# Two of eight PSUM copies of transposed probabilities per head pair go from VectorE to ScalarE

## Chip, cores and metric

The kernel runs on one core of a Trainium2 chip. The metric is the device time of one execution in microseconds.

## The reference

Block-causal attention (4 batches x 8 heads, 576 positions, head size 64, blocks of 64), then two feed-forward layers over 2304 tokens of width 512, all in float32.

```python
scores = scale * np.matmul(q, k.transpose(0, 1, 3, 2))
scores = np.where(block_i >= block_j, scores, -1000000000.0)
scores = scores - np.max(scores, axis=-1, keepdims=True)
attn = np.exp(scores)
attn = attn / (np.sum(attn, axis=-1, keepdims=True) + 1e-09)
out = np.matmul(attn, v)
...
h = x @ w_in                          # layer 1, 512 -> 2048 -> 512
x = (h * np.tanh(log1p(exp(h)))) @ w_out
...
xn = x / rms * rms_g                  # layer 2, 512 -> 1536 -> 512
g = xn @ w_gate
out = (g / (1 + np.exp(-g)) * (xn @ w_val)) @ w_out2
```

## The kernel before

The 32 heads are worked off as 16 pairs, then the feed-forward layers run in six phases. In a pair the queries fall into five tiles, handled as four items in the order tile 3, tile 2, tiles 1 and 0, tile 4 (the last 64 queries of both heads together). For an item TensorE writes scores to PSUM (tiles 3, 2 and 1 in three passes over high and low parts from the second pair on), VectorE takes the row maxima, ScalarE the exponentials, TensorE transposes the probabilities to PSUM, an engine copies them to SBUF, and TensorE multiplies them with the values. Eight such copies are made per pair, all by VectorE: two each for tiles 3, 2 and 4 and one each for tiles 1 and 0. Transposed probabilities, queries and keys of the next pair go through three PSUM banks in a ring, so that a transpose has to wait until the bank's previous content was copied out. ScalarE also copies the next pair's queries and keys (two copies each), between the exponentials of its second and third item. Every engine's queue is in order; semaphores join them.

Of the kernel before, what the change touches and what calls it, by code (L numbers as in the profile page):

```python
# [15 lines left out]
ACT = mybir.ActivationFunctionType  # L16
# [5 lines left out]
P = 128  # L22
# [3 lines left out]
PAIRS = HEADS // 2  # L26
# [75 lines left out]
def need(eng, sem, value):  # L102

    if value > 0:
        eng.wait_ge(sem, value)
# [7 lines left out]
def build(nc, q, k, v, w_in, w_out, w_gate, w_val, w_out2, rms_g, out):  # L113
# [8 lines left out]
    with ctx:  # L122
# [3 lines left out]
        def sem(name):  # L126
            return ctx.enter_context(nc.semaphore(name))
# [18 lines left out]
        pT4 = sb("pT4", [P, 5, P], at=attn)  # L146
        pT2 = sb("pT2", [P, 2, 3, P], at=attn)
# [61 lines left out]
        def ring(g, use):  # L209
            return 4 + (USES * g + use) % 3  # L210
# [26 lines left out]
        norm_done = sem("norm_done")  # L237
        pT_ps = sem("pT_ps")
        pT_out = sem("pT_out")
        r_stored = sem("r_stored")  # L240
        r_in = sem("r_in")
        x_summed = sem("x_summed")
# [82 lines left out]
        def _(sp):  # L325
# [15 lines left out]
                sp.dma_start(x_dram[g, :, 0:512], xT[:]).then_inc(x_stored, 16)  # L341

            def store_inverses(g):
                sp.wait_ge(pT_out, 8 * g + 8)
                sp.dma_start(r_dram, pT4[64:72, 4]).then_inc(r_stored, 16)

            def load_inverses(g):
# [36 lines left out]
            def load_wo(s, f):  # L384

                t = tiles(s) + f
                need(sp, wo_low, t - 2)
                if t < 3:
                    sp.wait_ge(pT_out, 8 * PAIRS)
                w = w_out if s < LAYER1 else w_out2  # L390
                sp.dma_start(wo_raw[:, t % 3], w[f * P:(f + 1) * P, :]).then_inc(wo_in[t % 3], 16)

# [175 lines left out]
        def _(act):  # L568
# [24 lines left out]
            def keys_out(g):  # L593
# [3 lines left out]
                    copied = act.activation(kHL[g % 2][:, 0, 0:512], ps[:, ring(g - 1, KEYS)], ACT.Copy)  # L597
                copied.then_inc(k_out, 1)

            queries_out(0)  # L600
            keys_out(0)
            for g in range(PAIRS):
                exp_item(g, 0)
                exp_item(g, 1)
                if g + 1 < PAIRS:
                    queries_out(g + 1)
                    keys_out(g + 1)
                exp_item(g, 2)
                exp_item(g, 3)

            def guess_both(q):
                act.wait_ge(ms_eps, q + 1)
# [49 lines left out]
            def seed_u2(n):  # L662
                s, l = phase(n)
                act.wait_ge(p1_done, n + 1)
                if n == 1:
                    act.wait_ge(pT_out, 8 * PAIRS)
                    act.wait_ge(x_last, PAIRS)
                if l == 0 and s:
                    act.wait_ge(o_dve, evacuated(s - 1) + 1)
                elif s >= LAYER1 and l % 2 and l > 1:  # L670
                    act.wait_ge(u_done, silus(n - 2, 2))
                elif s > LAYER1 and l == 1:
                    act.wait_ge(u_done, silus(n - 2, 2))
                act.activation(ps[:, bank_of(n, 1), 0:N], ps[:, bank_of(n, 0), 0:N], ACT.Copy).then_inc(seeded, 1)  # L674
# [144 lines left out]
        def _(dve):  # L819
# [75 lines left out]
            for g in range(PAIRS + 1):  # L895
                cur, last, more = g < PAIRS, g >= 1, g + 1 < PAIRS
                if last:
                    invert_sums(g - 1)
                if cur:
                    row_max(g, 0)  # L900
                if last:
                    probT_out(g - 1, 2, pT1[:], ring(g, PT1), 0)
                    probT_out(g - 1, 2, pT0[:], ring(g, PT0), 1)
                    normalise_last(g - 1)
                if cur:
                    row_max(g, 1)
                if last:
                    probT_out(g - 1, 3, pT4[:, 0:4], ring(g, PT4A), 0)
                    if more:

                        dve.wait_ge(tail_ps, g + 2)

                    need(dve, r_stored, 16 * (g - 1))
                    probT_out(g - 1, 3, pT4[:, 4:5], ring(g, PT4B), 1)
                if more:
                    tails_out(g + 1)
                if last:
                    x_out(g - 1)
                if cur:
                    row_max(g, 2)  # L920
                if last:
                    x_last_out(g - 1)
                if cur:
                    probT_out(g, 0, pT3[:, 0], ring(g, PT3A), 0)
                    probT_out(g, 0, pT3[:, 1], ring(g, PT3B), 1)
                    row_max(g, 3)
                    probT_out(g, 1, pT2[:, 0], ring(g, PT2A), 0)
                    probT_out(g, 1, pT2[:, 1], ring(g, PT2B), 1)

            def block_low(s, i):  # L930
# [206 lines left out]
        def _(pe):  # L1137
# [96 lines left out]
            def first_product(n):  # L1234

                s, l = phase(n)
                pe.wait_ge(w_low1, n + 1)
                pe.wait_ge(op_low, 4 * s + 1)
                if n < 2:
                    pe.wait_ge(exp_done, 4 * PAIRS - 1 + n)  # L1240
                elif l < 2:
                    pe.wait_ge((o_act, o_dve)[l], evacuated(s - 1) + 1 + l)
                elif s < LAYER1:
                    pe.wait_ge(mish_done, mished(n - 2, 1))
                else:
                    pe.wait_ge((silu_done, u_done)[n % 2], silus(n - 2, 1))
                if n == 1:
                    pe.wait_ge(pT_out, 8 * PAIRS)
                    pe.wait_ge(x_last, PAIRS)
                if n < 2:  # L1250

                    pe.matmul(ps[:, bank_of(n, 1), 0:N], wHL[n][:, A11, 0, 0:P], alternate(xb0[:, 0, 0]), start=True, stop=True)
                multiply(n, bank_of(n, 0), A11, low(xb0), True).then_inc(p1_done, 1)
# [117 lines left out]
            keys(0)  # L1371
            for g in range(PAIRS + 1):
                cur, last, more = g < PAIRS, g >= 1, g + 1 < PAIRS
                n = 8 * (g - 1)

                if cur:
                    scores(g, 0)
                if last:
                    pe.wait_ge(pT_out, n + 4)
                    pv(g - 1, 2).then_inc(pv_done, 1)  # L1380
                    pe.wait_ge(exp_done, 4 * g - 1)
                    probT(g - 1, 1, 0, ring(g, PT1), 0)
                    probT(g - 1, 1, 1, ring(g, PT1), 256).then_inc(pT_ps, 1)
                    probT(g - 1, 0, 0, ring(g, PT0), 0)
                    probT(g - 1, 0, 1, ring(g, PT0), 128).then_inc(pT_ps, 1)

                if cur:
                    scores(g, 1)
                else:
                    first_product(0)  # L1390
                if last:
                    pe.wait_ge(pT_out, n + 6)
                    pv(g - 1, 1)
                    pv(g - 1, 0).then_inc(pv_done, 1)
                    pe.wait_ge(norm_done, g)
                    for j in range(4):
                        tr = pe.transpose(ps[:, ring(g, PT4A), P * j:P * j + P], prob4[:, P * j:P * j + P], ident[:])  # L1397
                    tr.then_inc(pT_ps, 1)
                    pe.transpose(ps[:, ring(g, PT4B), 0:P], prob4[:, 512:640], ident[:]).then_inc(pT_ps, 1)
                if more:  # L1400
                    pe.wait_ge(tail_out, g + 1)
                    tails(g + 1)
                    need(pe, pT_out, n + 6)
                    queries(g + 1)

                if cur:
                    scores(g, 2)
                else:
                    fifth_product(0)
                if more:  # L1410
                    need(pe, pT_out, n + 7)
                    keys(g + 1)
                    pe.wait_ge(tail_out, g + 2)
                if last:
                    pe.wait_ge(pT_out, n + 8)
                    pv_last(g - 1)
                if cur:
                    pe.wait_ge(exp_done, 4 * g + 1)
                    if more:
                        pe.wait_ge(q_out, g + 2)  # L1420
                    probT(g, 3, 0, ring(g, PT3A), 0).then_inc(pT_ps, 1)
                    if more:
                        pe.wait_ge(k_out, g + 2)
                    probT(g, 3, 1, ring(g, PT3B), 0).then_inc(pT_ps, 1)

                if cur:
                    scores(g, 3)
                    need(pe, x_summed, g)
                    pe.wait_ge(v_in[g % 2], 48 * (g // 2 + 1))
                    pe.wait_ge(pT_out, n + 10)  # L1430
                    pv(g, 3).then_inc(pv_done, 1)
                    need(pe, x_last, g)
                    pe.wait_ge(exp_done, 4 * g + 2)
                    probT(g, 2, 0, ring(g, PT2A), 0).then_inc(pT_ps, 1)
                    probT(g, 2, 1, ring(g, PT2B), 0).then_inc(pT_ps, 1)
# [26 lines left out]
```

## Time and profile before

| | before |
|---|---|
| time, median of 3 (lowest to highest) | 966.7 us (966.28 to 966.87) |
| the profiled execution, its time and its span | 965.43 us, span 963.6 us |
| TensorE matmul busy | 937.4 us (97%) |
| VectorE busy | 664.5 us (69%) |
| ScalarE busy | 548.7 us (57%) |
| GpSimd busy | 332.5 us (35%) |
| granted TensorE clock | 0.999 of full speed |
| chain that ended last | PE 80%, DVE 9%, ACT 4%, issue 3% |
| L874, copies of transposed probabilities, VectorE | 128 copies, 67.3 us |
| L582, exponentials of tiles 3 to 0, ScalarE | 128, 66.1 us |

Busy times are sums over the span; PE is TensorE, DVE VectorE, ACT ScalarE, POOL GpSimd. The chain is the work that ended last, followed back from the end of the execution; "issue" is time in which an engine waited for nothing that the profile shows.

### The profile page before, as it was taken

To read this page: it belongs to the slowest core of one execution; us is meant where nothing else is said; L and a number is where in the kernel's file an instruction comes from. 1 tells how busy PE (TensorE), PEld (TensorE's weight loads), DVE (VectorE), ACT (ScalarE), POOL (GpSimd) and SP (SyncE) were. 2 spreads that over 40 slices of the span, in tenths; PEclk is the share of its full clock that TensorE was granted. 3 is DMA by queue.
4 is the path that set the end of the run, shared out by engine and by line. 5 is a ranking of instruction groups with operands and counts; after the bars stand their busy time and mean duration, and the time that the engine had idled before them with its cause. 6 is when DMAs were issued, how large, how long until landed. Compare 5 with 4: busy or idle time off the path is not lost.

```text
span 963.6 us, 17717 instructions
## 1 busy us (share of the span) xinstructions
PE 937.4 (97%) x6472; PEld 863.1 (90%) x6472; DVE 664.5 (69%) x998; ACT 548.7 (57%) x1009; POOL 332.5 (35%) x340
## 2 busy tenths in 40 slices
PE   7999999989999999999999999999999999999997
PEld 5766777669999999999999999998899988999986
DVE  5888888885747466474767648877778768686543
ACT  4555555546744476445866457656567555665432
POOL 1366545765610055001550015650045620255100
PEclk9999999999999999999999999999999999999999
DMA  5364646427222263113521244232163321423022
GB/s 123 89 167 107 157 114 151 116 79 212 81 63 66 90 184 99 55 56 128 160 84 56 55 146 128 88 99 56 54 198 89 89 66 45 131 80 99 20 66 66
DMA packets 157892, 96.64 MB, mean 100 GB/s; under 512 B 65265, under 2 KB 141169, under 8 KB 157809
## 3 DMA queue, kind: packets, MB, share of 16 engines
q1 hardware_dynamic: 156464, 94.96, 34.3%
q8 instruction: 54, 0.88, 0.4%
q10 hardware_dynamic: 1344, 0.56, 0.2%
q14 instruction: 30, 0.24, 0.1%
HBM read 81.27 MB, written 14.22 MB: 99 GB/s over the span
## 4 chain that ended last, share of the span: by engine, by line
PE 80%; DVE 9%; ACT 4%; issue 3%; DMA 2%; POOL 1%; SPq 0%; ACTq 0%; DVEq 0%
PE ps L1224 34%; PE ps L1336 18%; PE ps L1348 12%; PE ps L1208 4%; PE ps L1201 4%; DVE pT L874 2%; PE ps L1176 2%; PE ps L1190 2%; DVE wHL L944 1%; PE ps L1215 1%; DMA wop<-in_moe_w_in 1%; ACT wHL L636 1%; PE ps L1397 1%; PE ps L1158 1%; DVE rowsum_eps L851 1%
## 5 line engine op out<-in xcount | busy, mean ns | idle before, releaser
L1224 PE MATMUL ps<-xt,wHL 128*128 128x384 f32 x1440 | 255.1, 326 | 0.8 <-ACT u L686 0.8
L1224 PEld LDWEIGHTS ps<-xt,wHL 128*128 128x128 f32 x1440 | 237.0, 189 | 1.2 <-ACT u L686 1.1
L479 POOL TENSOR_TENSOR wop<-wop 128x256 f32<-128x256 f32 x60 | 56.0, 933 | 464.7 <-DMA wop<-in_moe_w_val 225.3
L1224 PE MATMUL ps<-xb,wHL 128*128 128x384 f32 x1080 | 199.0, 327 | 2.4 <-DVE col L1016 2.1
L1336 PE MATMUL ps<-uHL,wo 128*128 128x384 f32 x1152 | 189.2, 326 | 0.3 <-DVE uHL L1050 0.2
L1336 PEld LDWEIGHTS ps<-uHL,wo 128*128 128x128 f32 x1152 | 187.2, 189 | 1.4 <-issue 0.9
L1224 PEld LDWEIGHTS ps<-xb,wHL 128*128 128x128 f32 x1080 | 178.7, 189 | 5.9 <-DVE col L1016 5.6
L1050 DVE TENSOR_TENSOR uHL<-u,uHL 128x768 fp32r<-128x768 f32 x84 | 80.3, 956 | 101.0 <-ACT uHL L734 101.0
L734 ACT ACTIVATE uHL<-u 128x768 fp32r<-128x768 f32 x84 | 70.6, 840 | 136.9 <-PE ps L1336 75.0
L1348 PE MATMUL ps<-wo,uHL 128*128 128x512 f32 x648 | 141.5, 379 | 0.3 <-DVE uHL L1050 0.3
L1348 PEld LDWEIGHTS ps<-wo,uHL 128*128 128x128 f32 x648 | 122.0, 189 | 18.4 <-DVE uHL L1050 1.5
L582 ACT ACTIVATE prob<-ps,negmax 128x512 f32<-128x512 f32 (+3 forms) x128 | 66.1, 533 | 67.4 <-DVE negmax L845 67.4
L874 DVE COPY pT<-ps 128x512 f32<-128x512 f32 (+3 forms) x128 | 67.3, 567 | 20.0 <-PE ps L1201 19.0
L1022 DVE TENSOR_TENSOR col<-ps,u 128x384 f32<-128x384 f32 x60 | 33.4, 556 | 62.7 <-PE ps L1224 62.7
L636 ACT ACTIVATE wHL<-wop 128x1280 fp32r<-128x1280 f32 x59 | 74.7, 1266 | 3.2 <-POOL wop L482 3.2
L674 ACT ACTIVATE ps<-ps 128x384 f32<-128x384 f32 x60 | 28.5, 476 | 71.3 <-PE ps L1224 70.8
L944 DVE TENSOR_TENSOR wHL<-wop,wHL 128x768 fp32r<-128x768 f32 x59 | 69.0, 1169 | 0.0
L949 DVE TENSOR_TENSOR wHL<-wop,wHL 128x512 fp32r<-128x512 f32 x59 | 59.3, 1005 | 9.0 <-ACT wHL L642 9.0
L482 POOL TENSOR_TENSOR wop<-wop 128x256 f32<-128x256 f32 x60 | 62.2, 1036 | 0.0
L481 POOL TENSOR_TENSOR wop<-wop 128x256 f32<-128x256 f32 x60 | 60.5, 1008 | 4.7
L1056 DVE TENSOR_TENSOR wo<-wo_raw,wo 128x512 fp32r<-128x512 f32 x84 | 59.0, 703 | 0.7 <-ACT wo L744 0.7
L939 DVE TENSOR_TENSOR wHL<-wop,wHL 128x512 fp32r<-128x512 f32 x59 | 42.6, 722 | 18.6 <-ACT wHL L636 18.5
(126 smaller groups left out, 1213.4 us busy)
## 6 DMA issues: line engine op xcount, KB each, us to landing
wo_raw<-in_moe_w_out SPq DMA_DIRECT2D x84, 256.0 KB, 2.8
wop<-in_moe_w_in SPq DMA_DIRECT2D x48, 256.0 KB, 3.2
wop<-in_moe_w_gate SPq DMA_DIRECT2D x36, 256.0 KB, 3.3
wop<-in_moe_w_val SPq DMA_DIRECT2D x36, 256.0 KB, 3.2
xr<-x_scratch SPq DMA_DIRECT2D x12, 384.0 KB, 5.2
x_scratch<-x2sb SPq DMA_DIRECT2D x6, 768.0 KB, 3.3
xr<-x_scratch SPq DMA_DIRECT2D x6, 768.0 KB, 7.4
out_x<-osb SPq DMA_DIRECT2D x17, 256.0 KB, 3.1
```

Of the source, the lines that this page charges most:

```text
L481: pool.tensor_tensor(w[:, 3], w[:, 2], w[:, 0], ALU.subtract).then_inc(w_sum, 1)
L482: pool.tensor_tensor(w[:, 4], w[:, 0], w[:, 5], ALU.subtract).then_inc(w_sum, 1)
L582: e = act.activation(prob[t][:, p], ps[:, 2 * (i % 2) + p, c0:c0 + WIDTH[t]], ACT.Exp, bias=negmax[:, st:st + 1], accum_out=rowsum[:, st:s ...
L636: act.activation(wHL[n % 2][:, 0:5, 0], wop[n % 2][:, 0:5], ACT.Copy).then_inc(w_high1, 1)
L734: act.activation(uHL[t % 2][:, 0], u[:, f].rearrange("p c n -> p (c n)"), ACT.Copy).then_inc(uH_done, 1)
L874: dve.tensor_copy(dst, src).then_inc(pT_out, 1)
L944: dve.tensor_tensor(wHL[n % 2][:, S1:S3 + 1, 1], wop[n % 2][:, 2:5], wHL[n % 2][:, S1:S3 + 1, 0].bitcast(F32), ALU.subtract).then_inc(w_lo ...
L949: dve.tensor_tensor(wHL[n % 2][:, A22:S4 + 1, 1], wop[n % 2][:, 6:8], wHL[n % 2][:, A22:S4 + 1, 0].bitcast(F32), ALU.subtract).then_inc(w_ ...
L1050: dve.tensor_tensor(uHL[t % 2][:, 1], u[:, f].rearrange("p c n -> p (c n)"), uHL[t % 2][:, 0].bitcast(F32), ALU.subtract).then_inc(uL_done, 1)
L1224: mm = pe.matmul(ps[:, bank, 0:N], wHL[n % 2][:, k, b, i * P:(i + 1) * P], alternate(x[:, a, i]), start=start and i == 0 and m == 0, stop= ...
L1336: mm = pe.matmul(ps[:, bank, 0:N], wo[t % 3][:, b, d * P:(d + 1) * P], alternate(uHL[t % 2][:, a, c * N:(c + 1) * N]), start=f == 0 and m ...
L1348: mm = pe.matmul(ps[:, OUT_BANK[i]], uHL[t % 2][:, a, i * P:(i + 1) * P], alternate(wo[t % 3][:, b]), start=f == 0 and m == 0, stop=f == F ...
```

## The change

The first copy of tile 4 (pT4, 128x512) and the first of tile 2 (pT2, 128x384) are made by ScalarE and signal a new semaphore, pT_act. On ScalarE the copy of tile 4 of the pair before stands between the exponentials of the first and the second item, the copy of tile 2 behind those of the fourth. VectorE makes six copies per pair, and the waits on its counter are renumbered.

```diff
--- before.py
+++ after.py
@@ -237,6 +237,7 @@
         norm_done = sem("norm_done")
         pT_ps = sem("pT_ps")
         pT_out = sem("pT_out")
+        pT_act = sem("pT_act")
         r_stored = sem("r_stored")
         r_in = sem("r_in")
         x_summed = sem("x_summed")
@@ -341,7 +342,7 @@
                 sp.dma_start(x_dram[g, :, 0:512], xT[:]).then_inc(x_stored, 16)
 
             def store_inverses(g):
-                sp.wait_ge(pT_out, 8 * g + 8)
+                sp.wait_ge(pT_out, 6 * g + 6)
                 sp.dma_start(r_dram, pT4[64:72, 4]).then_inc(r_stored, 16)
 
             def load_inverses(g):
@@ -386,7 +387,7 @@
                 t = tiles(s) + f
                 need(sp, wo_low, t - 2)
                 if t < 3:
-                    sp.wait_ge(pT_out, 8 * PAIRS)
+                    sp.wait_ge(pT_out, 6 * PAIRS)
                 w = w_out if s < LAYER1 else w_out2
                 sp.dma_start(wo_raw[:, t % 3], w[f * P:(f + 1) * P, :]).then_inc(wo_in[t % 3], 16)
 
@@ -597,16 +598,26 @@
                     copied = act.activation(kHL[g % 2][:, 0, 0:512], ps[:, ring(g - 1, KEYS)], ACT.Copy)
                 copied.then_inc(k_out, 1)
 
+            def probT_out(g, i, dst, bank):
+
+                act.wait_ge(pT_ps, 2 * (4 * g + i) + 1)
+                src = ps[:, bank, 0:P * dst.shape[1]].rearrange("p (a b) -> p a b", b=P)
+                act.activation(dst, src, ACT.Copy).then_inc(pT_act, 1)
+
             queries_out(0)
             keys_out(0)
             for g in range(PAIRS):
                 exp_item(g, 0)
+                if g:
+                    probT_out(g - 1, 3, pT4[:, 0:4], ring(g, PT4A))
                 exp_item(g, 1)
                 if g + 1 < PAIRS:
                     queries_out(g + 1)
                     keys_out(g + 1)
                 exp_item(g, 2)
                 exp_item(g, 3)
+                probT_out(g, 1, pT2[:, 0], ring(g, PT2A))
+            probT_out(PAIRS - 1, 3, pT4[:, 0:4], ring(PAIRS, PT4A))
 
             def guess_both(q):
                 act.wait_ge(ms_eps, q + 1)
@@ -663,7 +674,7 @@
                 s, l = phase(n)
                 act.wait_ge(p1_done, n + 1)
                 if n == 1:
-                    act.wait_ge(pT_out, 8 * PAIRS)
+                    act.wait_ge(pT_out, 6 * PAIRS)
                     act.wait_ge(x_last, PAIRS)
                 if l == 0 and s:
                     act.wait_ge(o_dve, evacuated(s - 1) + 1)
@@ -905,7 +916,6 @@
                 if cur:
                     row_max(g, 1)
                 if last:
-                    probT_out(g - 1, 3, pT4[:, 0:4], ring(g, PT4A), 0)
                     if more:
 
                         dve.wait_ge(tail_ps, g + 2)
@@ -924,7 +934,6 @@
                     probT_out(g, 0, pT3[:, 0], ring(g, PT3A), 0)
                     probT_out(g, 0, pT3[:, 1], ring(g, PT3B), 1)
                     row_max(g, 3)
-                    probT_out(g, 1, pT2[:, 0], ring(g, PT2A), 0)
                     probT_out(g, 1, pT2[:, 1], ring(g, PT2B), 1)
 
             def block_low(s, i):
@@ -1245,7 +1254,8 @@
                 else:
                     pe.wait_ge((silu_done, u_done)[n % 2], silus(n - 2, 1))
                 if n == 1:
-                    pe.wait_ge(pT_out, 8 * PAIRS)
+                    pe.wait_ge(pT_out, 6 * PAIRS)
+                    pe.wait_ge(pT_act, 2 * PAIRS)
                     pe.wait_ge(x_last, PAIRS)
                 if n < 2:
 
@@ -1371,12 +1381,13 @@
             keys(0)
             for g in range(PAIRS + 1):
                 cur, last, more = g < PAIRS, g >= 1, g + 1 < PAIRS
-                n = 8 * (g - 1)
+                n = 6 * (g - 1)
 
                 if cur:
                     scores(g, 0)
                 if last:
-                    pe.wait_ge(pT_out, n + 4)
+                    pe.wait_ge(pT_out, n + 3)
+                    pe.wait_ge(pT_act, 2 * g - 1)
                     pv(g - 1, 2).then_inc(pv_done, 1)
                     pe.wait_ge(exp_done, 4 * g - 1)
                     probT(g - 1, 1, 0, ring(g, PT1), 0)
@@ -1389,7 +1400,7 @@
                 else:
                     first_product(0)
                 if last:
-                    pe.wait_ge(pT_out, n + 6)
+                    pe.wait_ge(pT_out, n + 5)
                     pv(g - 1, 1)
                     pv(g - 1, 0).then_inc(pv_done, 1)
                     pe.wait_ge(norm_done, g)
@@ -1400,7 +1411,7 @@
                 if more:
                     pe.wait_ge(tail_out, g + 1)
                     tails(g + 1)
-                    need(pe, pT_out, n + 6)
+                    need(pe, pT_out, n + 5)
                     queries(g + 1)
 
                 if cur:
@@ -1408,11 +1419,12 @@
                 else:
                     fifth_product(0)
                 if more:
-                    need(pe, pT_out, n + 7)
+                    need(pe, pT_act, 2 * g)
                     keys(g + 1)
                     pe.wait_ge(tail_out, g + 2)
                 if last:
-                    pe.wait_ge(pT_out, n + 8)
+                    pe.wait_ge(pT_out, n + 6)
+                    pe.wait_ge(pT_act, 2 * g)
                     pv_last(g - 1)
                 if cur:
                     pe.wait_ge(exp_done, 4 * g + 1)
@@ -1427,7 +1439,7 @@
                     scores(g, 3)
                     need(pe, x_summed, g)
                     pe.wait_ge(v_in[g % 2], 48 * (g // 2 + 1))
-                    pe.wait_ge(pT_out, n + 10)
+                    pe.wait_ge(pT_out, n + 8)
                     pv(g, 3).then_inc(pv_done, 1)
                     need(pe, x_last, g)
                     pe.wait_ge(exp_done, 4 * g + 2)
```

## Rows read from the trace of the kernel before

**Rows 1.** The timeline of VectorE, 31 to 43 us: start us, us, engine, line, operation.

```profile
30.54 1.02 DVE L874 COPY pT<-ps 128x384 f32<-128x384 f32 x2 [0.73 <-PE ps L1201]
...
34.92 0.95 DVE L845 TENSOR_REDUCE negmax<-ps 128x2 f32<-128x768 f32 x1
35.79 0.88 DVE L874 COPY pT<-ps 128x512 f32<-128x512 f32 x2
```

**Rows 2.** The timeline of ScalarE in the same stretch.

```profile
35.91 0.58 ACT L582 ACTIVATE prob<-ps,negmax 128x384 f32<-128x384 f32 x1 [1.42 <-DVE negmax L845]
...
38.03 0.60 ACT L595 ACTIVATE kT<-ps 128x512 f32<-128x512 f32 x1
38.52 0.59 ACT L597 ACTIVATE kHL<-ps 128x512 fp32r<-128x512 f32 x1
```

**Rows 3.** The timeline of TensorE in the same stretch.

```profile
35.07 0.65 PE L1397 MATMUL ps<-ident,prob 128*128 128x128 f32 x4
...
38.66 1.17 PE L1201 MATMUL ps<-ident,prob 128*128 128x128 f32 x8
```

## The prediction

> Where the change acts, the sixteen attention pairs, TensorE sets the pace: its queue is in order and is nearly always busy, so what counts is which signal reaches it last. One of them sits at zero slack. TensorE starts eight transposes at 38.66 us; the fifth, four steps of about 0.11 us on, at about 39.10 us, needs the key copies of ScalarE, and the last of those ends at 38.52 + 0.59 = 39.11 us [rows 2, 3]. From the second exponentials, at 35.91 us, to there ScalarE has no pause.
>
> The change puts a copy of 512 columns ahead of these exponentials. It can start only when the four transposes that begin at 35.07 us have ended, 0.65 us later, at 35.72 us; consecutive ScalarE copies of this width start 0.49 us apart (38.03 to 38.52 us). The exponentials then start at 35.75 + 0.49 = 36.24 us, not 35.91 us, and the key copies end 0.33 us late [rows 2, 3]. TensorE waits for that, and scores, probabilities and values after it shift by the same. This meets the fourteen pairs that have both the extra copy and a next pair's keys: 14 x 0.33 = 4.6 us.
>
> VectorE loses one 512-column copy, half of the 0.88 us group at 35.79 us or somewhat more, but behind it the engine only waits for TensorE sooner; that returns nothing [rows 1]. The other copy, half of the 1.02 us group at 30.54 us, now runs beside its twin, after the last exponentials. That frees VectorE about 0.1 us earlier ahead of the row maxima; undisturbed pairs don't need it, since TensorE was not waiting, and the few pairs where GpSimd holds VectorE up may return 0.1 us each, some 0.4 us in all [rows 1]. Sum: 966.7 + 4.6 - 0.4 = 970.9 us.
>
> The strongest way to the other side: if the key signal has slack that the modelled ends of TensorE hide, and the pairs held up by VectorE each win back the whole 0.5 us of a copy moved away, the time would be about 964 us.
>
> I predict 970.9 us, range 967.0 to 973.2 us; faster 0.11, within 0.2% 0.13, slower 0.76.

## The result and the profile after

The changed kernel is slower by about half a per cent.

| | before | changed |
|---|---|---|
| median of 5 (lowest to highest) | 966.7 us (965.0 to 968.9) | 971.4 us (970.32 to 972.4) |
| ratio, with its 95% interval | | 1.0047 (1.0029 to 1.0064) |
| profiled execution: span | 963.6 us | 968.6 us |

The page of the changed kernel, parts 1 and 4: each engine's busy time, and the chain that ended last.

```profile
span 968.6 us, 17736 instructions
PE 943.7 (97%) x6472; PEld 866.2 (89%) x6472; DVE 652.3 (67%) x966; ACT 561.9 (58%) x1041; POOL 332.8 (34%) x340
PE 75%; DVE 9%; ACT 9%; issue 3%; DMA 2%; POOL 1%; SPq 0%; ACTq 0%; DVEq 0%
```

VectorE lost 12.2 us of work (664.5 to 652.3), ScalarE gained 13.2 us (548.7 to 561.9). ScalarE's share of the chain went from 4% to 9%, TensorE's from 80% to 75%: more of the chain now runs over ScalarE.

The timeline of ScalarE in the changed kernel, for a pair like that of [rows 2] (L605 is the moved copy, L598 the last key copy, L596 the one before):

```profile
36.76 0.60 ACT L605 ACTIVATE pT<-ps 128x512 f32<-128x512 f32 x1 [1.27 <-PE ps L1408]
37.25 0.57 ACT L583 ACTIVATE prob<-ps,negmax 128x384 f32<-128x384 f32 x1
...
39.32 0.62 ACT L596 ACTIVATE kT<-ps 128x512 f32<-128x512 f32 x1
39.79 0.63 ACT L598 ACTIVATE kHL<-ps 128x512 fp32r<-128x512 f32 x1
```

The timeline of TensorE there, which answers to [rows 3] (L1408 transposes tile 4, L1210 tile 3, L1185 are the next scores):

```profile
36.06 0.66 PE L1408 MATMUL ps<-ident,prob 128*128 128x128 f32 x4
...
39.65 0.66 PE L1210 MATMUL ps<-ident,prob 128*128 128x128 f32 x4
40.48 0.66 PE L1210 MATMUL ps<-ident,prob 128*128 128x128 f32 x4 [0.17 <-ACT kHL L598]
41.06 1.19 PE L1185 MATMUL ps<-kT,qT 64*64 64x512 f32 x8
```

In the kernel before, the line that answers to the last of these was:

```profile
39.76 1.19 PE L1176 MATMUL ps<-kT,qT 64*64 64x512 f32 x8
```

The moved copy waits for tile 4's transposes (36.06 + 0.66 = 36.72 us) and starts at 36.76 us. The exponentials start 37.25 - 36.06 = 1.19 us after those transposes began, where it was 35.91 - 35.07 = 0.84 us. The key copies end at 39.79 + 0.63 = 40.42 us, and the second half of tile 3's transposes, one run of eight before, now starts apart, at 40.48 us. Before, the eight ran for 1.10 us to the next scores (38.66 to 39.76 us); now it is 41.06 - 39.65 = 1.41 us.

The chain of waits of the changed kernel, 34 to 48 us (start, length, what), passes through ScalarE from the moved copy to the keys:

```profile
36.12 0.61 PE ps L1408 x4
36.73 0.02 issue
36.76 0.60 ACT pT L605
37.35 1.12 ACT prob L583 x4
38.48 0.49 ACT qT L589
38.97 0.49 ACT qHL L591
39.45 0.49 ACT kT L596
39.94 0.49 ACT kHL L598
40.43 0.04 issue
40.48 0.66 PE ps L1210 x4
```

What TensorE waited for from 10 to 210 us (us in total, times, longest), first in the changed kernel, then the same wait before:

```profile
PE ps L1217 <- DVE pT L885: 4.7, 15, 1.2
...
PE ps L1210 <- ACT kHL L598: 2.5, 14, 0.3
```

```profile
PE ps L1201 <- ACT kHL L597: 0.3, 1, 0.3
```

Fourteen pairs are listed against one. The one, the first pair, waits in both kernels, so thirteen waits are new; with tile 4's copy moved alone, and in a second profile of the changed kernel, fourteen are. The one that is missing here falls where TensorE's clock was low (ninth distance, below). The total of 2.5 us is less than the loss, since the modelled ends of the transposes cover part of each wait: four of them are listed with 0.66 us, though all eight took 1.10 us before. The distance from pair to pair counts all of it. It is worked out from the starts of the row maxima of tile 4 (VectorE, once a pair). There are fifteen distances. Ten are alike within 0.02 us in each profile; the fifth, sixth, ninth, fourteenth and fifteenth are disturbed. The first fourteen distances hold one copy of a next pair's keys each; the fifteenth holds none. In the changed kernel the clock was at full speed (1.00) in every stretch of 4 us from 18 to 66 us, where four of the ten lie, so the 12.25 us are no matter of the clock.

| distance between pairs, us | ten alike | 5th | 6th | 9th | 14th | 15th | all 15 |
|---|---|---|---|---|---|---|---|
| before | 11.94 | 12.75 | 13.31 | 13.75 | 13.07 | 12.45 | 184.7 |
| changed | 12.25 | 13.11 | 12.25 | 15.33 | 13.42 | 13.94 | 190.5 |
| tile 4's copy moved alone | 12.25 | 13.11 | 13.63 | 14.06 | 13.40 | 13.92 | 190.6 |
| tile 2's copy moved alone | 11.93 | 12.79 | 11.93 | 13.74 | 13.09 | 12.46 | 183.4 |
| tile 4's copy behind the second exponentials | 12.40 | 13.27 | 12.40 | 14.22 | 13.57 | 14.01 | 191.5 |
| queries' first copy on VectorE | 11.94 | 12.62 | 13.13 | 15.16 | 12.92 | 12.27 | 185.5 |
| before, with an added copy that waits for nothing | 11.94 | 12.75 | 13.31 | 13.72 | 13.08 | 12.45 | 184.7 |
| changed kernel, profiled again | 12.25 | 13.12 | 12.24 | 14.06 | 13.42 | 13.89 | 189.2 |

### The profile page after: what moved, and what is told of

It reads as the page before. It is cut to its first block, busy times and chain, and to the rows that moved or that the text cites. A ratio compares the mean times of both kernels' runs of the same rounds, so it can differ in the third digit from the quotient of the medians.

```text
span 968.6 us, 17736 instructions
## 1 busy us (share of the span) xinstructions
PE 943.7 (97%) x6472; PEld 866.2 (89%) x6472; DVE 652.3 (67%) x966; ACT 561.9 (58%) x1041; POOL 332.8 (34%) x340
## 3 DMA queue, kind: packets, MB, share of 16 engines
HBM read 81.27 MB, written 14.22 MB: 99 GB/s over the span
## 4 chain that ended last, share of the span: by engine, by line
PE 75%; DVE 9%; ACT 9%; issue 3%; DMA 2%; POOL 1%; SPq 0%; ACTq 0%; DVEq 0%
PE ps L1233 33%; PE ps L1346 18%; PE ps L1358 12%; PE ps L1217 4%; PE ps L1210 3%; DVE pT L885 2%; PE ps L1185 2%; ACT prob L583 2%; DVE wHL L953 1%; PE ps L1199 1%; PE ps L1408 1%; ACT wHL L647 1%; DMA wop<-in_moe_w_in 1%; ACT pT L605 1%; DVE wHL L958 1%
## 5 line engine op out<-in xcount | busy, mean ns | idle before, releaser
L1346 PE MATMUL ps<-uHL,wo 128*128 128x384 f32 x1152 | 189.2, 326 | 0.3 <-DVE uHL L1059 0.2
L885 DVE COPY pT<-ps 128x512 f32<-128x512 f32 (+2 forms) x96 | 51.8, 555 | 31.7 <-PE ps L1210 25.0
L958 DVE TENSOR_TENSOR wHL<-wop,wHL 128x512 fp32r<-128x512 f32 x59 | 59.4, 1007 | 8.9 <-ACT wHL L653 8.8
L856 DVE TENSOR_REDUCE negmax<-ps 128x2 f32<-128x1024 f32 (+1 forms) x64 | 50.8, 815 | 9.4 <-PE ps L1204 9.1
```

The source lines that it names most:

```text
L885: dve.tensor_copy(dst, src).then_inc(pT_out, 1)
L958: dve.tensor_tensor(wHL[n % 2][:, A22:S4 + 1, 1], wop[n % 2][:, 6:8], wHL[n % 2][:, A22:S4 + 1, 0].bitcast(F32), ALU.subtract).then_inc(w_ ...
L1346: mm = pe.matmul(ps[:, bank, 0:N], wo[t % 3][:, b, d * P:(d + 1) * P], alternate(uHL[t % 2][:, a, c * N:(c + 1) * N]), start=f == 0 and m ...
```

## Experiments

### One copy at a time

The first run moves only tile 4's copy. This edit and those of the next two runs are shown against the changed kernel, without the renumbered waits:

```diff
                 exp_item(g, 3)
-                probT_out(g, 1, pT2[:, 0], ring(g, PT2A))        # ScalarE
...
+                    probT_out(g, 1, pT2[:, 0], ring(g, PT2A), 0) # VectorE, as before
                     probT_out(g, 1, pT2[:, 1], ring(g, PT2B), 1)
```

> Only the copy of tile 4 is moved to ScalarE; the copy of tile 2 is back on VectorE. My theory (the tile 4 copy ahead of the second exponentials makes the key copies late, and TensorE waits for them in 14 pairs) expects the whole loss: undisturbed pairs at 12.25 us, like the changed kernel, and 971.2 us. The rival theory (both copies, and their extra signals, share the loss) expects undisturbed pairs at about 12.1 us and about 969 us.

Measured: 971.86 us, ratio to before 1.0055 (1.0037 to 1.0073), ten distances at 12.25 us. The whole loss is in this copy.

The second moves only tile 2's copy:

```diff
                 exp_item(g, 0)
-                if g:
-                    probT_out(g - 1, 3, pT4[:, 0:4], ring(g, PT4A))        # ScalarE
...
                 if last:
+                    probT_out(g - 1, 3, pT4[:, 0:4], ring(g, PT4A), 0)     # VectorE, as before
```

> Only the copy of tile 2 is moved to ScalarE; the copy of tile 4 is back on VectorE. My theory expects no wait for the key copies, undisturbed pairs at 11.94 us as before, and 966.5 us. The rival (both copies share the loss) expects about 12.1 us and 969 us.

Measured: 965.18 us, ratio 0.9987 (0.9975 to 0.9998), ten distances at 11.93 us. The rival, that both copies share the loss, falls. This half of the change even gains a little (the interval ends just below 1), and the table shows where: the sixth distance is 11.93 us, not 13.31 us. VectorE's and GpSimd's timelines there, of the kernel before:

```profile
80.06 1.82 DVE L851 TENSOR_SCALAR rowsum_eps<-rowsum 128x8 f32<-128x8 f32 x1
```

```profile
78.81 4.29 POOL L491 TENSOR_TENSOR wHL<-wop,wHL 128x512 fp32r<-128x512 f32 x3
```

and VectorE's and GpSimd's with tile 2's copy moved:

```profile
79.88 0.20 DVE L859 TENSOR_SCALAR rowsum_eps<-rowsum 128x8 f32<-128x8 f32 x1
```

```profile
78.77 4.30 POOL L492 TENSOR_TENSOR wHL<-wop,wHL 128x512 fp32r<-128x512 f32 x3
```

An operation on eight columns, which takes 0.16 us in an undisturbed pair, was held for 1.82 us while three GpSimd instructions ran. With one copy less ahead of it, VectorE came to it 0.18 us earlier (0.14 us relative to GpSimd's start), and it went through in 0.20 us. So 0.1 to 0.2 us freed on VectorE gave back 13.31 - 11.93 = 1.38 us in that one pair, and nothing in the others.

### Where the copy stands on ScalarE

```diff
                 exp_item(g, 0)
-                if g:
-                    probT_out(g - 1, 3, pT4[:, 0:4], ring(g, PT4A))
                 exp_item(g, 1)
+                if g:
+                    probT_out(g - 1, 3, pT4[:, 0:4], ring(g, PT4A))
```

> The changed kernel with ScalarE's copy of tile 4 behind the second exponentials in place of ahead of them. Theory: ScalarE then has no gap from the exponentials to the key copies in which part of the copy can hide, the key copies end a whole pitch of 0.48 us late, not 0.33 us: undisturbed pairs at 12.41 us and 966.7 + 14 x 0.48 = 973.4 us. Rival (the loss is ScalarE standing still at the head of its queue until the transposes are done): behind the exponentials the transposes are done long before, nothing stands still, undisturbed pairs at 11.94 us and 966.7 us.

Measured: 972.13 us, ratio 1.0055 (1.004 to 1.007), ten distances at 12.40 us. The timelines of ScalarE and of TensorE of this run:

```profile
38.09 0.58 ACT L583 ACTIVATE prob<-ps,negmax 128x384 f32<-128x384 f32 x1 [1.42 <-DVE negmax L856]
...
39.21 0.59 ACT L605 ACTIVATE pT<-ps 128x512 f32<-128x512 f32 x1
39.69 0.60 ACT L589 ACTIVATE qT<-ps 128x512 f32<-128x512 f32 x1
```

```profile
39.86 0.66 PE L1167 MATMUL ps<-ident,raw_k 128*128 128x128 f32 x4 [0.28 <-ACT pT L605]
...
41.18 1.29 PE L1210 MATMUL ps<-ident,prob 128*128 128x128 f32 x8
```

Nothing stands still ahead of the copy any more, yet a pair takes 0.46 us longer than before, close to the copy's pitch of 0.48 us (39.21 to 39.69 us). Standing still at the head of the queue is not the whole price; in the changed kernel's place it hides part of it. Two things I had not expected: TensorE meets most of the delay at another point, 0.28 us at the transposes of the keys, whose PSUM bank the late copy frees; and the total is 1.3 us less than 973.4 us. By whole times alone this run can't be told from the changed kernel (972.13 against 971.4 us); the distances tell them apart. In the profile the sixth distance is 12.40 us against 13.31 us before, which is 1.4 us less than 13.31 + 0.46.

### The same copy, with nothing to wait for

Here the edit is against the kernel before:

```diff
                 exp_item(g, 0)
+                if g:
+                    act.activation(spare[:], kHL[g % 2][:, 0, 0:512].bitcast(F32), ACT.Copy)
                 exp_item(g, 1)
```

> The kernel before with one more ScalarE copy of 512 columns in the very place of the moved one (ahead of the second exponentials), but of data that is long there, into a buffer that nothing reads; VectorE still makes all eight copies. Theory: the copy falls into the 1.4 us in which ScalarE waits for the row maxima, so it costs nothing: undisturbed pairs at 11.94 us, 966.7 us; what costs in the change is that its copy can't start before the transposes of tile 4. Rival (the added ScalarE work, 0.5 us a pair, costs by itself): 12.2 us or more and about 971 us.

Measured: 966.55 us, ratio 0.9999 (0.9987 to 1.0011), ten distances at 11.94 us. The timeline of ScalarE:

```profile
34.28 0.63 ACT L606 ACTIVATE spare<-kHL 128x512 f32<-128x512 f32 x1
35.80 0.58 ACT L583 ACTIVATE prob<-ps,negmax 128x384 f32<-128x384 f32 x1 [0.90 <-DVE negmax L848]
```

In the same place of the queue, the copy falls into ScalarE's gap and still leaves 0.90 us of it. The work on ScalarE costs nothing by itself; what costs is when it can start. This copy reads SBUF and not PSUM, so it doesn't rule out that reading PSUM costs; the next run does, since both moved copies stay there.

### Both copies stay on ScalarE, and the keys come in time

Against the changed kernel:

```diff
# ScalarE
-                copied = act.activation(qT[g % 2][:, 0:512], ps[:, ring(g - 1, QUERIES)], ACT.Copy, scale=0.125)
                 if g:
+                    act.wait_ge(qT_dve, g)
                     copied = act.activation(qHL[g % 2][:, 0, 0:512], ps[:, ring(g - 1, QUERIES)], ACT.Copy, scale=0.125)
# VectorE, behind tails_out(g + 1)
+                    dve.wait_ge(q_ps, g + 2)
+                    dve.tensor_scalar(qT[(g + 1) % 2][:, 0:512], ps[:, ring(g, QUERIES)], 0.125, None, ALU.mult)\
+                        .then_inc(qT_dve, 1)
```

(For the first pair ScalarE keeps this copy. ScalarE reads the bank only behind VectorE, so that the two never read it at once.)

> The changed kernel, but from the second pair on the first of ScalarE's two copies of the queries is made by VectorE, in the room that the moved copy left there. Theory: the key copies end 0.49 us earlier than in the changed kernel, 0.15 us before TensorE asks for them, the wait is gone, undisturbed pairs take 11.94 us and the kernel 966.7 us, although tile 4 and tile 2 are still copied by ScalarE. Rival (ScalarE's copies from PSUM are what costs, by their signals or by contention): still about 12.2 us and 971 us.

Measured: 965.13 us, ratio 0.998 (0.9967 to 0.9993), ten distances at 11.94 us. The timelines of ScalarE and TensorE:

```profile
35.37 0.60 ACT L608 ACTIVATE pT<-ps 128x512 f32<-128x512 f32 x1 [1.26 <-PE ps L1414]
...
38.13 0.59 ACT L601 ACTIVATE kHL<-ps 128x512 fp32r<-128x512 f32 x1
```

```profile
38.26 1.17 PE L1216 MATMUL ps<-ident,prob 128*128 128x128 f32 x8
```

The moved copy still waits for its transposes, but the last key copy starts 0.13 us ahead of the eight transposes (it was 39.79 us against 39.65 us, 0.14 us behind), and they run in one piece again. One ScalarE copy less between the exponentials and the keys undoes the loss in every undisturbed pair, so the cause is the lateness of the keys.

To see what sets 11.94 us then, TensorE's wait of 0.16 us ahead of tile 1's products was taken away:

```diff
-                    pe.wait_ge(pT_out, n + 5)
+                    pe.wait_ge(pT_out, n + 4)
                     pv(g - 1, 1)
+                    pe.wait_ge(pT_out, n + 5)
                     pv(g - 1, 0).then_inc(pv_done, 1)
```

> The run with the queries' first copy on VectorE, and in addition TensorE starts the products of tile 1 once the transposed tile 1 is copied, and waits for tile 0's copy only ahead of tile 0's products (before, it waited for both). That takes away the 0.16 us for which TensorE stands still there. But the transposes of tile 4 behind it wait for VectorE's normalisation, which ends only about 0.05 us before they start. I expect undisturbed pairs at 11.89 us and 965.9 us; if TensorE's wait alone counted, 11.78 us and 964.4 us.

Measured: 965.74 us, ratio 0.9987 (0.9975 to 1.0), ten distances at 11.94 us: no gain. TensorE's timeline:

```profile
33.62 0.88 PE L1223 MATMUL ps<-pT,raw_v 128*64 128x128 f32 x12
34.66 0.66 PE L1415 MATMUL ps<-ident,prob 128*128 128x128 f32 x4 [0.17 <-DVE prob L875]
```

The whole wait moved to tile 4's transposes; my 0.05 us of gain did not come either. VectorE's copies of tiles 1 and 0, and the normalisation behind them, set this point.

### A version that beats both

The copies of tiles 1 and 0 go to ScalarE instead, into the gap ahead of the first exponentials; VectorE then goes straight from the first row maxima to the normalisation. The edit is against the kernel before:

```diff
# ScalarE
             for g in range(PAIRS):
+                if g:
+                    probT_out(g - 1, 2, pT1[:], ring(g, PT1), 0)
+                    probT_out(g - 1, 2, pT0[:], ring(g, PT0), 1)
                 exp_item(g, 0)
# VectorE
-                    probT_out(g - 1, 2, pT1[:], ring(g, PT1), 0)
-                    probT_out(g - 1, 2, pT0[:], ring(g, PT0), 1)
                     normalise_last(g - 1)
# TensorE
-                    pe.wait_ge(pT_out, n + 6)
+                    pe.wait_ge(pT_act, 2 * g - 1)
                     pv(g - 1, 1)
+                    pe.wait_ge(pT_act, 2 * g)
                     pv(g - 1, 0).then_inc(pv_done, 1)
```

> The kernel before, with the copies of tiles 1 and 0 (512 and 256 columns) on ScalarE ahead of the first exponentials, in place of those of tiles 4 and 2, and with the split wait between the products of tile 1 and tile 0. Theory: ScalarE stands idle there (2.4 us), the copies need no place between the second exponentials and the key copies, and VectorE reaches the normalisation and the second row maxima sooner, so the key copies come about 0.5 us earlier and TensorE's 0.16 us wait goes: undisturbed pairs at 11.75 us, 963.5 us. Rival (work moved to ScalarE costs wherever it stands): 12.1 us or more and above 968 us.

Measured: 962.48 us, ratio 0.9959 (0.9947 to 0.9971), the pairs alike at 11.71 us.

With tile 2's first copy on ScalarE too, behind the last exponentials as in the change:

> As the run with tiles 1 and 0 on ScalarE, and the first copy of tile 2 there too, behind the last exponentials: three of the eight copies. Theory: undisturbed pairs at 11.75 us like that run, the pairs in which GpSimd holds VectorE up a little shorter: 963 us. Rival: above 968 us.

Measured: 961.74 us, ratio 0.9948 (0.9936 to 0.996), the pairs alike at 11.71 us. The two intervals overlap, so the gain of the second over the first is not settled. Timelines of ScalarE and TensorE of the second:

```profile
35.14 0.87 ACT L609 ACTIVATE pT<-ps 128x512 f32<-128x512 f32 x2 [2.12 <-PE ps L1220]
...
40.26 0.59 ACT L598 ACTIVATE kHL<-ps 128x512 fp32r<-128x512 f32 x1
```

```profile
35.99 0.88 PE L1227 MATMUL ps<-pT,raw_v 128*64 128x128 f32 x12
36.80 0.66 PE L1419 MATMUL ps<-ident,prob 128*128 128x128 f32 x4
...
40.39 1.17 PE L1220 MATMUL ps<-ident,prob 128*128 128x128 f32 x8
```

ScalarE waits 2.12 us for the transposes here as well, and it costs nothing: the last key copy still starts 0.13 us ahead of the eight transposes (40.26 against 40.39 us). Neither TensorE wait is left: 11.94 - 0.16 = 11.78 us, and the measured 11.71 us is a little below it.

### Do the ninth and fifteenth distances belong to the change?

Both are long in the changed kernel's profile, and the granted clock was low there. Each kernel was profiled once more, unchanged.

> The changed kernel once more, for its profile alone. In its first profile the granted TensorE clock fell in three short stretches (0.57 at 8 to 12 us, 0.57 at 124 to 128 us, 0.69 at 204 to 208 us), in pairs that took 1.2 to 1.6 us longer for it. If these dips belong to this kernel, they return at the same places, and the pair distances are the same as before, 15.33 and 13.94 us for the ninth and fifteenth. If they come and go between executions, the dips stand elsewhere or are missing, while the undisturbed pairs keep 12.25 us, and the dips are no part of the steady loss.

> The kernel before once more, for its profile alone. Undisturbed pairs at 11.94 us. Its first profile showed no dip of the clock in the attention stage; if dips come and go between executions, this one may have one, with a pair 1.2 to 1.6 us longer.

Measured: 968.75 us and 966.79 us, one execution each, so only the profiles count. Busy time of TensorE, instructions, granted clock (share of full speed), DMA share and GB/s by stretch, first in the changed kernel's first profile, then in its second:

```profile
8.00:12.00 4.00, 3.77 (x15) 0.57 0.66 134
...
124.00:128.00 4.00, 3.53 (x23) 0.57 0.53 118
...
204.00:208.00 4.00, 4.00 (x36) 0.69 0.24 84
```

```profile
8.00:12.00 4.00, 2.71 (x18) 1.00 0.64 132
...
124.00:128.00 4.00, 3.87 (x52) 1.00 0.40 86
...
200.00:204.00 4.00, 3.90 (x40) 0.57 0.18 67
```

The dip of the ninth distance was gone, and with it 15.33 - 14.06 = 1.27 us. That of the fifteenth came back (13.89 us). The kernel before showed neither, twice (13.73 and 12.47 us), and kept 11.94 us. So the first is an accident of an execution; the one profile of the version with a query copy on VectorE had such a dip at its ninth distance too (15.16 us, granted clock 0.75 and 0.82). The second occurred in all four profiles in which TensorE waited for tile 4's late copy or the keys behind it, though not only there: three of the faster versions (the one with the split wait and the two with tiles 1 and 0 on ScalarE) had low stretches near the fifteenth distance too (0.50 to 0.75).

## Why the prediction was right

**The cause.** The change is slower because ScalarE's copy of tile 4 makes its copies of the next pair's keys late, and TensorE waits for them once in each of the fourteen pairs that have both. This is what the prediction said. ScalarE's queue is in order; the copy stands ahead of the second exponentials and can't start until TensorE has transposed tile 4. From those exponentials to the last key copy ScalarE had no pause, and in the kernel before that copy ended just when TensorE needed its PSUM bank (39.11 us against about 39.10 us). With tile 4's copy moved alone the kernel took 971.86 us, 1.0055 times the kernel before (1.0037 to 1.0073), as slow as with both (971.4 us). With both left on ScalarE but one query copy taken off ScalarE ahead of the keys, the wait was gone and it took 965.13 us, ratio 0.998 (0.9967 to 0.9993).

**The size of the wait.** Forecast: 0.33 us in fourteen pairs, 4.6 us. Measured: from one pair's row maxima of tile 4 to the next pair's it took 11.94 us before and 12.25 us after, in the ten of fifteen such distances that nothing else disturbs (undisturbed pairs below). That is 0.31 us, and 14 x 0.31 = 4.3 us. The sum of durations on either side of the wait gave it; the waits as the profile lists them, 2.5 us in all, would have given little more than half. The sum let the copy start 0.03 us behind the transposes without saying from what; in the changed kernel it was 0.04 us (36.72 to 36.76 us).

**What hides and what doesn't.** The prediction took 0.33 us, not the copy's full pitch (start to start) of 0.49 us, because ScalarE would have waited for the row maxima anyway. Placed behind the second exponentials, where nothing of it is hidden, the copy cost 0.46 us a pair (12.40 us). There TensorE met most of the delay at the key transposes, whose PSUM bank the late copy frees, and not at the key copies. A copy of the same size in the original place, but with nothing to wait for, cost nothing: 966.55 us, ratio 0.9999 (0.9987 to 1.0011). ScalarE's load, 57% of the span, was never the matter.

**VectorE's freed time.** The prediction said that the copy taken off VectorE in the middle of a pair returns nothing. That held: the kernel with tile 4's copy moved alone gained nothing in any of the fifteen distances. The copy of tile 2, moved alone, left undisturbed pairs at 11.93 us.

**The term that was mis-sized, and luck.** The prediction gave the pairs in which GpSimd holds VectorE up 0.1 us each, 0.4 us in all. Tile 2's copy moved alone shows that it doesn't work so evenly: 965.18 us, ratio 0.9987 (0.9975 to 0.9998), with 1.38 us gained in the sixth of the fifteen distances (13.31 to 11.93 us) and none in the others. A small VectorE operation, held for 1.82 us there, was reached 0.18 us earlier and took 0.20 us. The changed kernel has this gain too (12.25 us in the sixth distance). The clock took it back, for which the prediction had no term: in both profiles of the changed kernel the last distance ran partly at a lowered TensorE clock and took 13.94 and 13.89 us against 12.45 us. That is 1.5 us, and none of it is the wait for keys, since the last pair has no next one. The two cancel, and that is luck: the total of 971.4 us lies nearer the forecast of 970.9 us than the single terms justify.

**The other side.** The prediction named a way to a faster kernel: slack of the key signal behind the modelled ends of TensorE, and pairs held up by VectorE that win back a whole copy each. There was no slack: the wait showed in full. One pair of the five disturbed ones won much, 1.38 us.

**What stays open.** Why the clock falls in the last distance with the change and not before is not shown; the moments of waiting are nearly the same (1.24 and 0.69 us against 1.20 and 0.68 us). Over whole executions the granted clock averaged 0.994 to 0.997 in five of the changed kernel (median 0.996) and 0.995 to 1.0 in 23 of the kernel before (median 0.999). An estimate from the medians is 0.003 x 967 us, about 3 us a run at most, so the clock may take more than the one dip shows. Outside the fifteen distances the profiles differ as well: behind the last of these marks the changed kernel took 760.3 and 760.4 us, the kernel before 761.8 and 761.1 us, and ahead of the first 17.8 and 17.0 us against 17.1 and 19.1 us. A VectorE operation right behind the last mark was held for 3.10 us in one profile of the kernel before and took 0.16 us in the other, so how much of this belongs to the change isn't settled. The version with one query copy on VectorE is 0.2% faster than the kernel before although its undisturbed pairs are not. In its one profile the fifth, sixth, fourteenth and fifteenth distances were 0.13 to 0.18 us shorter, 0.6 us in all, and the stretch behind the last mark took 760.2 us; against that stands 1.4 us lost to a clock dip in the ninth.

## What to carry to other kernels

Before work is moved to a less busy engine, look at what follows it in that engine's queue: how late may the next signals come, and can the moved work start before its slot? The same kernel gains 0.5% (961.74 us, ratio 0.9948, 0.9936 to 0.996) when ScalarE takes copies whose input comes while it would stand idle anyway and the keys stay in time, and loses 0.5% when it takes one that delays a signal without slack. Take the price from the distance of a repeated mark, such as one operation of each pair, since it holds what lists of waits hide.

## What the runs showed of the hardware

**VectorE is held up or not, by where it meets GpSimd.** In a stretch in which GpSimd ran three two-input operations of about 1.4 us each back to back (78.81 to 83.10 us), a VectorE operation from SBUF to SBUF on eight columns took 1.82 us in place of 0.16 us, but 0.20 us when it came 0.14 us earlier against them. All twelve profiles agree: it took 1.80 to 1.84 us in the seven in which it started 1.25 to 1.30 us behind the first GpSimd operation, and 0.18 to 0.21 us in the five in which it started 1.10 to 1.13 us behind. In another such pair of the kernel before, the normalisation of 576 columns took 1.27 us in place of 0.52 us during a GpSimd operation, while the copies from PSUM just ahead of it ran at their usual 1.01 us for two. The Trainium skill, GPSIMD Engine Reference, section Key points, says that GpSimd shares its SBUF interfaces with VectorE and contends with VectorE instructions in a 2-port mode or with two SBUF inputs; the Trainium skill, VectorE: DVE Perf Modes, section Why PSUM operands drop a tier, says that an operand in PSUM rules the 2-port mode out. The trace fits both, though it doesn't show the mode of an operation.

**ScalarE copies overlap.** In both kernels a copy of 512 columns from PSUM shows 0.59 to 0.63 us, but the next instruction starts 0.47 to 0.52 us after it, mostly 0.48 or 0.49 us; the second number is what one more copy costs. The Trainium skill, ScalarE: Activation LUTs, section What ACT_TABLE_LOAD costs, gives 186 ns + 0.833 ns per column and an overlap of about 93 ns; an estimate from it is 0.61 us, one each 0.52 us. The trace agrees for the duration and is mostly a little shorter for the pitch.

**The TensorE clock can fall for a few microseconds behind a wait.** In stretches of 4 us the granted clock averaged 0.57, that is mostly the lower level of 1.2 GHz. In the last distance the twenty products with the values took 1.33 us, against 0.80 us at full clock. TensorE had waited twice before it, 1.24 and 0.69 us; the kernel before had waited 1.20 and 0.68 us there and kept 1.00. Such a dip made a pair 1.3 to 1.5 us longer, and one of them came and went between executions of one kernel (ninth distance 15.33 and 14.06 us), so a single profile should not be asked for differences of a microsecond.
